# Expert weights that land raw in their slots, and a new split of the expert phase among the engines

### What is the reference?

```python
# 1. gated recurrent attention (2 x 8 heads, 768 steps, head size 40): y
x = y.transpose(0, 2, 1, 3).reshape(1536, 320)
# 2. dense layer
h = x @ w_in                                   # 320 -> 2048
g = h * np.tanh(np.log1p(np.exp(h)))           # h itself above 20
x = g @ w_out                                  # 2048 -> 320
# 3. eight experts, one for each token
e_idx = np.argmax(x @ w_gate, axis=1)          # gate_w: softmax value of the chosen one
eom = sigmoid(x @ w_output_gate)
for e in range(8):
    mask = e_idx == e
    ye = np.maximum(x[mask] @ w1[e], 0) @ w2[e]   # 320 -> 1024 -> 320
    out[mask] = gate_w[mask, None] * eom[mask, e, None] * ye
```

### Which lines change?

- Experts 3 to 7 are loaded like 1 and 2, raw into the low half of their slot. The DMA queue's engine (SyncE) itself waits until the slot's last expert has been used, for w1 and w2 apart.
- ScalarE rounds the pieces of experts 1 to 7 and does nothing else in the blocks.
- GpSimd only subtracts: pieces 3 to 5 of expert 1 and all of experts 2 to 7. It gathers the rows of blocks 0 to 7 first, then splits experts 1 and 2, then gathers the other eleven blocks. VectorE subtracts pieces 0 to 2 of expert 1.
- VectorE does all copies of a block out of PSUM (rows, both halves of the hidden rows, both halves of the turned hidden rows, outputs).
- TensorE's warming matmuls in the routing: 8 after the ranks, 10 before the first rows are turned (8 before), 3 after.
- One table is gone, and the scales are spread after the first block's rows instead of before.

```diff
 # SyncE
+            for e in range(SLOTS, EXPERTS):
+                freed = sp.value_load(ends_tab[0:1, e - SLOTS:e - SLOTS + 1], min_val=1, max_val=BLOCKS)
+                sp.wait_ge(eh_made, 2 * freed)
+                load_raw(e, range(NKC))
+                sp.wait_ge(ey_made, freed)
+                load_raw(e, range(NKC, PIECES_PER_EXPERT))
 # GpSimd
-                if not act_hi:
-                    pool.wait_ge(piece_in[n % 2], 32 * (n // 2 + 1))
-                    pool.tensor_scalar(hi, src, 1.0, 0.0, ALU.mult, ALU.add).then_inc(piece_hi, 1)
...
-            for b in range(BLOCKS):
+            def split_raw(e, j):
+                hi, lo, src = raw_piece(e, j)
+                pool.wait_ge(raw_hi, (e - 1) * PIECES_PER_EXPERT + j + 1)
+                pool.tensor_tensor(lo, src, hi.bitcast(F32), ALU.subtract).then_inc(raw_lo, 1)
+            for b in range(8):
                 load_rows(b)
+            for j in range(RAW_DVE, PIECES_PER_EXPERT):
+                split_raw(1, j)
+            for j in range(PIECES_PER_EXPERT):
+                split_raw(2, j)
+            for b in range(8, BLOCKS):
+                load_rows(b)
             for e in range(SLOTS, EXPERTS):
+                for j in range(PIECES_PER_EXPERT):
+                    split_raw(e, j)
 # ScalarE: x_hi, keep_h, hT_hi are gone
+            for e in range(2, EXPERTS):
+                for j in range(PIECES_PER_EXPERT):
+                    lead_raw(e, j)
 # VectorE
+            def keep_x(b):
+                dve.wait_ge(xb_turned, b + 1)
+                if not is0(b):
+                    dve.wait_ge(eh_made, 2 * b)
+                dve.tensor_copy(xbT[:, 0, :], ps[:, T_PS, 0:NKC * P]).then_inc(xb_hi, 1)
...
             def keep_h(b):
-                dve.wait_ge(eh_made, 2 * b + 2)
...
-                dve.tensor_copy(h_row[:, 512:EF], ps[:, EH_PS + 1, :]).then_inc(eh_dve, 1)
+                for k in range(2):
+                    dve.wait_ge(eh_made, 2 * b + 1 + k)
+                    dve.tensor_copy(h_row[:, k * 512:(k + 1) * 512], ps[:, EH_PS + k, :]).then_inc(eh_done, 1)
+            def keep_hT(b):
+                if not is0(b):
+                    dve.wait_ge(ey_made, b)
+                for k in range(2):
+                    dve.wait_ge(ht_turned, 2 * b + 1 + k)
+                    dve.tensor_scalar(hT[:, 0, k * 512:(k + 1) * 512], ps[:, EHT_PS + k, :], 0.0, None, ALU.max).then_inc(ht_hi, 1)
                 for k in range(2):
                     dve.wait_ge(ht_hi, 2 * b + 1 + k)
...
             row_scales()
-            x_lo(0)
-            for j in range(3):
-                split_raw(1, j)
+            keep_x(0)
+            spread_scales()
+            for j in range(RAW_DVE):
+                split_raw(j)
             keep_scales()
             dve_block(0)
-            for j in range(3, PIECES_PER_EXPERT):
-                split_raw(1, j)
-            split_raw(2, 0)
-            dve_block(1)
-            for j in range(1, PIECES_PER_EXPERT):
-                split_raw(2, j)
-            with dve.Fori(2, BLOCKS - 1) as b:
+            with dve.Fori(1, BLOCKS - 1) as b:
                 dve_block(b)
 # TensorE
+            keep_warm(EY_PS, WARM_RANKS)
             by_rows(TOK_PS, at_blk).then_inc(rows_found, 1)
...
-            keep_warm(EY_PS, WARM_EXPERTS)
+            keep_warm(EY_PS, WARM_ROWS)
             turn_rows(0)
+            keep_warm(EY_PS, WARM_FIRST)
             pe.wait_ge(tables_done, 1)
```

More of the change, by code:

```diff
@@ L58 @@
 CONSTS = 16
-RAWS = (1, 2)
+RAW_DVE = 3
 XS_SEMS = 4
@@ L75 @@
 START_WARM = (2, 5, 6, 4)
-WARM_EXPERTS = 8
+WARM_RANKS, WARM_ROWS, WARM_FIRST = 8, 10, 3
 def build_program(nc, qT, kT, k_tok, v_tok, i_gate, f_gate, o_gate, w_in, w_out, w_gates, w1, w2, out):
@@ L92, in build_program @@
     wts = at("wts", [P, SLOTS * SLOT], F32R, 0)
-    raw = {e: at(f"raw{e}", [P, HALF], F32, 4 * (e * SLOT + HALF)) for e in RAWS}
+    raw = [at(f"raw{k}", [P, HALF], F32, 4 * (k * SLOT + HALF)) for k in range(SLOTS)]
     W_IN_HI, W_IN_LO = SLOT, SLOT + NKC * FF
@@ L188, in build_program @@
     slot_tab = small("slot_tab", [1, BLOCKS], I32)
-    need_tab = small("need_tab", [1, BLOCKS], I32)
     raw_tab = small("raw_tab", [1, BLOCKS], I32)
@@ L248, in build_program @@
         piece_in = [sem("piece_in0"), sem("piece_in1")]
-        raw_in = {e: [sem(f"raw_in{e}_{j}") for j in range(PIECES_PER_EXPERT)] for e in RAWS}
-        raw_hi, raw_lo = sem("raw_hi"), sem("raw_lo")
+        raw_in = [[sem(f"raw_in{k}_{j}") for j in range(PIECES_PER_EXPERT)] for k in range(SLOTS)]
+        raw_hi, raw_lo, raw_dve = sem("raw_hi"), sem("raw_lo"), sem("raw_dve")
         consts, prep, selx_built = sem("consts"), sem("prep"), sem("selx_built")
@@ L254, in build_program @@
         scan = sem("scan")
-        slot_free = sem("slot_free")
         abs_done, kw_zeroed, ones_built = sem("abs_done"), sem("kw_zeroed"), sem("ones_built")
@@ L278, in build_program @@
         xb_turned, xb_hi, xb_lo = sem("xb_turned"), sem("xb_hi"), sem("xb_lo")
-        eh_made, eh_act, eh_dve = sem("eh_made"), sem("eh_act"), sem("eh_dve")
+        eh_made, eh_done = sem("eh_made"), sem("eh_done")
         ht_turned, ht_hi, ht_lo = sem("ht_turned"), sem("ht_hi"), sem("ht_lo")
@@ L305, in heads, with piece_number, raw_landed, first_piece @@
             return t[:].rearrange("p (h n) -> p h n", h=HEADS)
-        def piece_number(e, j):
-            return MISH_PIECES + (e if e == 0 else e - len(RAWS)) * PIECES_PER_EXPERT + j
+        def piece_number(j):
+            return MISH_PIECES + j
         def raw_piece(e, j):
             a, w = (j * EF, EF) if j < NKC else (NKC * EF + W2_PIECES[j - NKC][0] * DM, W2_PIECES[j - NKC][1] * DM)
[L314 to L319, removed]
+            s = e % SLOTS * SLOT + a
+            return wts[:, s:s + w], wts[:, s + HALF:s + HALF + w], raw[e % SLOTS][:, a:a + w]
+        def raw_landed(e, j):
+            loads = (e if e % SLOTS == 0 else e + SLOTS) // SLOTS
+            return 16 * loads * (P // KC[j][1] if j < NKC else 1)
+        def first_piece(j):
+            src = stage[piece_number(j) % 2]
             if j < NKC:
-                a = s + j * EF
+                a = j * EF
                 return wts[:, a:a + EF], wts[:, a + HALF:a + HALF + EF], src[:]
             c0, cn = W2_PIECES[j - NKC]
-            a, w = s + NKC * EF + c0 * DM, cn * DM
+            a, w = NKC * EF + c0 * DM, cn * DM
             return wts[:, a:a + w], wts[:, a + HALF:a + HALF + w], src[:, 0:w]
@@ L333, in first_chunk @@
                 j += 1
-            hi, lo, src = piece_of(0, j)
+            hi, lo, src = first_piece(j)
             w = src.shape[-1]
@@ L337, in first_chunk @@
             c0, c1 = (w * m // parts) // 2 * 2, (w * (m + 1) // parts) // 2 * 2
-            return piece_number(0, j), hi[:, c0:c1], lo[:, c0:c1], src[:, c0:c1], m == 0, m == parts - 1
+            return piece_number(j), hi[:, c0:c1], lo[:, c0:c1], src[:, c0:c1], m == 0, m == parts - 1
         @block.sync
@@ L406, in _, with first_expert_loads @@
                 mish_piece(t)
-            def expert_loads(e, js):
-                for j in js:
-                    n = piece_number(e, j)
+            def first_expert_loads():
+                for j in range(PIECES_PER_EXPERT):
+                    n = piece_number(j)
                     if j < NKC:
-                        load_rows_of(n, w1[e], j)
+                        load_rows_of(n, w1[0], j)
                     else:
@@ L414, in expert_loads @@
                         load_piece(n, stage[n % 2][:, 0:cn * DM].rearrange("p (c n) -> p c n", n=DM),
-                                   w2[e].rearrange("(c p) n -> p c n", p=P)[:, c0:c0 + cn, :])
+                                   w2[0].rearrange("(c p) n -> p c n", p=P)[:, c0:c0 + cn, :])
             def store_x2(n):
@@ L420, in store_x2, with load_raw @@
                 sp.dma_start(x2d[n * GTOK:(n + 1) * GTOK, :].rearrange("(i p) n -> p i n", p=P), x2_new[:]).then_inc(x2_out, 16)
-            expert_loads(0, range(PIECES_PER_EXPERT))
-            expert_loads(RAWS[-1] + 1, range(2))
+            first_expert_loads()
             for n in range(GROUPS - 1):
                 store_x2(n)
-            def load_raw(e):
-                for j in range(PIECES_PER_EXPERT):
+            def load_raw(e, js=range(PIECES_PER_EXPERT)):
+                for j in js:
                     _, _, dst = raw_piece(e, j)
@@ L432, in load_raw @@
                         for i in range(P // kn):
-                            sp.dma_start(dst[i * kn:(i + 1) * kn], w1[e][k0:k0 + kn, :]).then_inc(raw_in[e][j], 16)
+                            sp.dma_start(dst[i * kn:(i + 1) * kn], w1[e][k0:k0 + kn, :]).then_inc(raw_in[e % SLOTS][j], 16)
                     else:
@@ L436, in load_raw @@
                         sp.dma_start(dst.rearrange("p (c n) -> p c n", n=DM),
```

(97 more changed lines are left out.)

### What does the profiler show before the change?

The page is one execution under the profiler, slowest core; times in us unless marked ns, Lnnn a source line. Parts: engine busy times, 40 slices in busy tenths (PEclk is TensorE's granted clock), DMA queues, the critical chain, the costliest instruction groups (busy, mean ns, idle before and its releaser), DMA issues.

```text
span 489.8 us, 9560 instructions
## 1 busy us (share of the span) xinstructions
PE 444.8 (91%) x2924; PEld 408.3 (83%) x2924; DVE 299.5 (61%) x661; ACT 234.7 (48%) x508; POOL 224.0 (46%) x252
## 2 busy tenths in 40 slices
PE   2999999889999999999999956899999999969993
PEld 1588788889999999999999943698998989858882
DVE  4388888799996678667766649674333343332331
ACT  3655555298876567756766663422222232211210
POOL 3576676122121111111111105738898888797501
PEclk9999999999999999999999976899999999998998
DMA  7666664211121000000100493423443454422100
GB/s 245 170 191 175 196 189 119 78 43 46 63 88 42 0 2 15 25 0 0 40 0 0 135 358 93 116 68 84 154 112 125 128 147 114 141 96 99 56 10 1
DMA packets 36211, 46.08 MB, mean 94 GB/s; under 512 B 15596, under 2 KB 29040, under 8 KB 36176
## 3 DMA queue, kind: packets, MB, share of 16 engines
q1 hardware_dynamic: 33396, 38.02, 26.6%
q0 software_dynamic: 1824, 5.09, 3.6%
q10 hardware_dynamic: 956, 2.51, 1.5%
HBM read 41.57 MB, written 5.08 MB: 95 GB/s over the span
## 4 chain that ended last, share of the span: by engine, by line
PE 61%; POOL 13%; DMA 10%; DVE 9%; issue 5%; ACT 1%; SPq 1%; POOLq 0%; DVEq 0%; ACTq 0%
PE ps L1281 14%; PE ps L1283 13%; PE ps L1282 13%; DMA stage<-w 8%; POOL wts L487 8%; PE ps L1222 4%; POOL wts L485 4%; PE ps L1297 2%; PE ps L1295 2%; PE ps L1164 2%; PE ps L1229 2%; PE ps L1322 2%; PE ps L1200 2%; DMA qT_sb<-qT 1%; PE ps L1211 1%
## 5 line engine op out<-in xcount | busy, mean ns | idle before, releaser
L544 POOL TENSOR_SCALAR u_buf<-u_buf 128x384 f32<-128x384 f32 x64 | 33.6, 525 | 152.9 <-ACT u_buf L656 152.9
L487 POOL TENSOR_TENSOR wts<-stage,wts 128x1024 fp32r<-128x1024 f32 (+3 forms) x42 | 92.8, 2210 | 18.4 <-DVE xtile L890 15.9
L1281 PE MATMUL ps<-wts,g_hi 128*128 128x320 f32 x192 | 59.5, 310 | 2.3 <-DVE g_lo L939 2.3
L1283 PE MATMUL ps<-wts,g_lo 128*128 128x320 f32 x192 | 59.3, 309 | 0.0
L1282 PE MATMUL ps<-wts,g_hi 128*128 128x320 f32 x192 | 59.0, 307 | 0.0
L922 DVE SCALAR_TENSOR_TENSOR n_buf<-u_buf 128x384 f32<-128x384 f32 x64 | 35.5, 555 | 37.5 <-POOL u_buf L544 37.5
L656 ACT ACTIVATE u_buf<-ps 128x384 f32<-128x384 f32 x64 | 31.3, 489 | 48.5 <-PE ps L1297 48.5
L754 ACT ACTIVATE hT<-ps 128x512 fp32r<-128x512 f32 x38 | 20.7, 595 | 63.9 <-PE ps L1454 63.9
L1281 PE MATMUL ps<-wts,hT 128*128 x152 | 48.5, 319 | 1.7 <-DVE hT L1119 1.7
L1283 PE MATMUL ps<-wts,hT 128*128 x152 | 47.0, 309 | 0.0
L1282 PE MATMUL ps<-wts,hT 128*128 x152 | 46.9, 309 | 0.0
(11 more groups left out here) (225 smaller groups left out, 1145.3 us busy)
## 6 DMA issues: line engine op xcount, KB each, us to landing
stage<-w SPq DMA_DIRECT2D x12, 512.0 KB
stage<-w SPq DMA_DIRECT2D x12, 480.0 KB
stage<-w SPq DMA_DIRECT2D x12, 256.0 KB
stage<-w_out SPq DMA_DIRECT2D x5, 480.0 KB
stage<-w_in SPq DMA_DIRECT2D x4, 512.0 KB
raw<-w SPq DMA_DIRECT2D x4, 512.0 KB, 5.6
kT_sb<-kT SPq DMA_DIRECT2D x24, 80.0 KB
sig_o<-o_gate ACTq DMA_DIRECT2D x3, 640.0 KB, 6.6
```

The source lines that it names most:

```text
L487: pool.tensor_tensor(lo[:], src[0:rows], hi[0:rows].bitcast(F32), ALU.subtract).then_inc(piece_lo, 1)
L544: pool.tensor_scalar(u_buf[b][:], u_buf[b][:], E20, 0.0, ALU.min, ALU.max).then_inc(c_done, 1)
L1281: pe.matmul(out, lhs[0], rhs[0], start=first, stop=False)
L1283: return pe.matmul(out, lhs[1], rhs[0], start=False, stop=last)
```

### What were the times without the change?

| | |
|---|---|
| median of 3 runs | 493.28 us |
| profiled execution: time, span | 491.76 us, 489.8 us |
| PE (TensorE matmul) busy | 444.8 us, 91% |
| DVE (VectorE) busy | 299.5 us, 61% |
| ACT (ScalarE) busy | 234.7 us, 48% |
| POOL (GpSimd) busy | 224.0 us, 46% |
| mean granted TensorE clock | 0.972 |

### What was expected?

The prediction took GpSimd's pace to bound the late expert phase. Its terms, -5.3 - 2.0 - 1.7 - 1.4 + 0.7 = -9.7 us, gave 483.6, taken down to 483.2 for the quicker runs' 492.5; range 480.2 to 487.2.

### What happened to the run time?

Faster: a run takes 2.7% less time than it did.

The changed kernel took 480.15, 480.36 and 482.00 us in its undisturbed runs and 487.56 us in the median of all six; the ratio to the kernel before is 0.9729, with a 95% interval of 0.9667 to 0.9792. That is 13.4 us of 493.28.

The account below looks back on a forecast made before the run.

Parts of the forecast that it names:

- 7.3 in the sum: Late expert phase: TensorE's 5.3 us wait for GpSimd's weight pieces and 2.0 us of half clock behind it go.
- The clock term: First expert block, at clock 0.51: added warming may keep 2.4 GHz and give up to 2.9 us; half, 1.4, counted.
- the 0.7 of the sum: Last block: VectorE doing both halves of every copy, with nothing beside it, costs about 0.7 us more than 1.7.
- The strongest counter-case: Expert blocks: VectorE's in-order copies delay each of 19 blocks by 0.7 us, 13 us, giving 497; slower had chance 0.03.
- The other worry: Start of expert 3: GpSimd could reach it 2 us late, as eleven row gathers now stand before it.

### Why the prediction held, and where its terms were off

The prediction was 483.2 us with a range of 480.2 to 487.2, and faster by over 2% with a chance of 0.52, hardly better than even. The ratio of 0.9729 is 13.4 us of 493.28, where 9.7 had been summed; the undisturbed runs lie between 480.15 and 482.00 us, so the range held only at its lower end. The times below count from TensorE's first turn of the dense layer's last rows, behind the attention stage, and are split at its turn of the fourth block's hidden rows.

**The main cause: the late experts' weights no longer pace TensorE.** The prediction took the whole wait of TensorE for GpSimd's pieces, 5.3 us, and 2.0 us of half clock behind its long part as gone. That is what happened. In the changed kernel's traces TensorE has no wait for GpSimd at all. When the kernel before was left as it was, but GpSimd did only 64 columns of each piece of experts 3 to 7 and the rest was left out, the stretch from the fourth block to the end fell from 149.6 to 141.9 us: 7.7 us, against 7.3 in the sum. The changed kernel needs 142.5 there.

**Both halves of the change were needed in this order of GpSimd's work.** The prediction gave the gain to the rounding and the staging together, and counted six of the widest pieces, 21 us of GpSimd's work an expert before and 14.4 after. The work is 19.4 and 13.2 us. In the kernel before an expert took 22.0 us. With ScalarE rounding but the two staging buffers put back, GpSimd had only 13.2 us of work, yet 22.1 us passed, because a buffer was reloaded only after its piece was subtracted, and TensorE waited 15.4 us. So taking the rounding off GpSimd alone did not change the pace: the round of the two buffers holds it at 22. With raw landing kept and GpSimd rounding again, an expert took 19.4 us without a pause, and TensorE waited 10.4 us. Two blocks of TensorE last 17 us: 19.4 and 22.1 are over that, 13.2 is under. Against the second trace of the changed kernel these two lost 20 and 15 us behind the fourth block.

Taking away either half was even slower than the kernel before (162.3 and 157.8 us behind the fourth block against 149.6), at a pace that was no worse. What differs most is the start: the changed order first gives GpSimd nine pieces of experts 1 and 2 and eleven more row gathers, so it began expert 3 in these two runs 5 and 12 us behind the turn of the fourth block, and 10 us ahead of it in the kernel before. That raw landing alone gains nothing is therefore shown only with the late start; with the early one it was not tried.

A page of the Trainium skill bears on GpSimd's part: GPSIMD Engine Reference, 3.1 Elementwise, gives an add of two tensors of 2,048 fp32 columns 1.96 times VectorE's duration on GpSimd. Here the traces agree: in the changed kernel a 1024-column subtraction took 2.41 us on GpSimd and, in the group of three pieces that VectorE does, 1.22 us there, 1.98 times.

**The start of the expert phase gave 3.4 to 5.1 us, where 3.1 were counted.** Counted were 1.7 us for VectorE's splits of experts 1 and 2, which leave the first blocks, and 1.4 for the first block's clock. The step from the third to the fourth block went from 9.97 to 8.49 us, 1.5 us, and that from the first to the second from 10.12 to 9.87, 0.25 us, which together make the 1.7 counted. With the light GpSimd work in the kernel before, the step from the third to the fourth block stayed at 9.73, so it does not hang on GpSimd; no run moved VectorE's splits alone. The clock term was not a steady one: with the same warming, the first block's matmuls were partly at half clock in two traces and wholly at 2.4 GHz in two others, with 1.7 us between them. With the old warming in the changed kernel, three of five undisturbed runs were 0.8 to 2.8 us above the changed kernel's (the other two, at 488.65 and 489.32, have no trace), and the trace was 0.1 to 1.7 us longer, so by the traces the warming is a small part of the gain.

**The last block cost more than foreseen.** VectorE alone makes the last block's hT; TensorE's wait for it rose from 1.66 to 2.30 us, and this 0.6 us is the 0.7 of the sum. Not in the sum: in all five traces with this copying, part of the product behind that wait ran at half clock. In the first of them the matmuls of 320 columns start 0.267 us apart instead of 0.147 for eleven of them, 1.3 us.

**The strongest counter-case did not occur.** It said that VectorE's in-order copies might delay each block by 0.7 us. By the traces VectorE works 5.9 us in a block (6 had been estimated), and from the third to the eighteenth block a block takes (467.57 - 340.17) / 15 = 8.49 us, slightly less than before. In the kernel before with the light GpSimd work it takes (480.49 - 368.98) / 13 = 8.58 us, so these 0.08 us, 1.2 us in all, do not come from the weights' pace; they may lie in how the copies and waits of a block are now arranged, which was not tried. This was missing in the sum, too. The other worry, that GpSimd would reach expert 3 2 us late, did not come true: it was done about 2 us before TensorE could begin that expert's first block (an estimate: three experts in 39.18 us from 359.89, so the first until 372.95; the turn ahead of that block ran from 374.14 to 375.18).

Put together for the first trace of the changed kernel, behind the fourth block: -7.7 for the weights' pace, -1.2 for the block's length, +0.6 and +1.3 for the last block make -7.0; measured were -7.1. With the 3.4 us ahead of the fourth block this is 10.5 us, and 12.0 in the second trace, whose first block ran at full clock. That the sum of 9.7 came so near is in part luck: the two effects that it lacked, -1.2 and +1.3, cancel. The rest of the 13.4 us between the undisturbed runs is not explained.

### What carries over to other kernels?

For a stage that is fed through buffers, compare the time that a unit of work gives the consumer with two numbers: the work of the slowest feeding engine, and the round of one buffer (issue, landing, every operation on it) divided among the buffers. Where the larger of them is over it, the feed falls behind with every unit, and relieving the smaller buys nothing; how long that stays hidden depends on the feed's head start, so a change that also moves the start has to be judged by both. If the final place of the data is free long before it is needed, landing there takes the second number away. When a change takes away two possible causes at once, put each back alone, and keep the start the same if you can.

### What did the runs show of the hardware?

- The same program with the same warming ran its first expert block at granted clock 0.66 (314 to 319 us) in one execution and at 1.00 in another, with waits of TensorE ahead of it that differ by less than 0.1 us (2.57 and 2.48 us for the first rows, 0.95 and 0.94 for the turned rows).
- TensorE's wait before the last product was 1.66 us in the two traces of the old copying that were looked at, and the clock stayed full; at 2.30 us the product was partly at half clock in all five traces of the new copying. In two of them it began at full clock and fell about 1.4 and 0.7 us after the product's start.
- Two staging buffers of 512 KB gave one expert (six pieces) in 22.0 us with rounding and subtraction on GpSimd, and in 22.1 us with the rounding on ScalarE; landed in their final place, the same pieces took 19.4 us with both operations on GpSimd and 13.2 us with the subtraction alone.
